# Attention units taken in pairs on the tensor engine, with the work between groups at fixed pairs

## The diff under test

All three engines walk the units in steps of two. PE takes the scores of u and u+1, the turning of u-2, two tiles with v, then the turning of u-1. ACT and DVE keep their order within a unit. The five `choose` operations of a step, on DVE before behind five different units, now come three behind one pair and two behind the next. The turned cluster logits are copied by ACT into a tile `lg_tok` in SBUF, which `choose` reads in place of PSUM. Inverses, shares, one-hot turning and logits have fixed pairs of a step, and some waits change with them.

```diff
@@ -54,13 +54,18 @@
-LATER_CHOICES_AT = (0, 1, 2)
-FIRST_CHOICES_AT = (10, 11)
-SHARES_AT = (0, 3)
-WEIGH_AT = 5
-ONEHOT_AT = 5
-LOGITS_AT = 9
-LOGITS_TURN_AT = 10
+EVEN_X_AT = 0
+ODD_X_AT = 6
+ODD_INVERSE_AT = 0
+EVEN_INVERSE_AT = 6
+ODD_SHARE_AT = 2
+EVEN_SHARE_AT = 8
+CHOICES_AT = {2: (0, 1, 2), 4: (3, 4)}
+WEIGH_AT = 4
+ONEHOT_AT = 6
+LOGITS_AT = 10
+LOGITS_TURN_AT = 0
 CARRY_AT = 1
 EXPERTS_AT = 4
@@ -146,6 +151,7 @@
         kB = [[sb(f"kB{r}{a}", [P, S], F32R) for a in range(2)] for r in range(2)]
         lgT = sb("lgT", [P, HALF])
+        lg_tok = sb("lg_tok", [P, HALF])
         best = sb("best", [P, 4 * T])
         is_best = sb("is_best", [P, 4 * T, C])
         pick = sb("pick", [P, 4 * T, C])
@@ -235,6 +241,7 @@
         lgT_ready = sem("lgT_ready")
         lgT_copied = sem("lgT_copied")
         lg_ready = sem("lg_ready")
+        lg_copied = sem("lg_copied")
         lg_read = sem("lg_read")
         onehot_ready = sem("onehot_ready")
         onehotT_ready = sem("onehotT_ready")
@@ -558,6 +565,11 @@
                 wait_past(act, lg_ready, n)
                 act.activation(lgT[:, :], pv[:, 0 if n == 1 else 1, 0:HALF], ACT.Copy).then_inc(lgT_copied, 1)
+            def copy_lg(n):
+                act.wait_ge(lg_ready, n + 1)
+                wait_past(act, lg_read, n)
+                act.activation(lg_tok[:, :], pv[:, 0 if n == 1 else 1, 0:HALF], ACT.Copy).then_inc(lg_copied, 1)
             def copy_hot(n):
                 act.wait_ge(onehotT_ready, n + 1)
                 for a in range(2):
@@ -594,25 +606,34 @@
             copy_lgT(0)
             copy_lgT(1)
+            copy_lg(0)
+            copy_lg(1)
             act.wait_ge(const_dve, 6)
             copy_hot(0)
-            for u in range(ALL_UNITS + VALUES_LAG):
+            for u in range(0, ALL_UNITS + VALUES_LAG, 2):
                 n, i = u // UNITS, u % UNITS
-                if 0 <= u - TURN_LAG < ALL_UNITS:
-                    copy_left(u - TURN_LAG)
-                if u < ALL_UNITS:
-                    exps(u)
+                for w in (u, u + 1):
+                    if 0 <= w - TURN_LAG < ALL_UNITS:
+                        copy_left(w - TURN_LAG)
+                    if w < ALL_UNITS:
+                        exps(w)
                 if n == 0 and i == WEIGH_AT:
                     act.wait_ge(out_gates_ready, 1)
                     act.activation(out_gates[:, :, :],
                                    pv[:, 1, 0:CT * D].rearrange("p (c e) -> p c e", c=CT)[:, :, 0:BLK],
                                    ACT.Copy).then_inc(out_gates_copied, 1)
+                if i == ODD_INVERSE_AT and n > 0:
+                    widen(2 * n - 1)
+                if i == LOGITS_TURN_AT and 0 < n < STEPS - 1:
+                    copy_lg(n + 1)
+                if i == ODD_SHARE_AT and n > 0:
+                    copy_shares(2 * n - 1)
+                if i == EVEN_INVERSE_AT and n < STEPS:
+                    widen(2 * n)
                 if i == ONEHOT_AT and n + 1 < STEPS:
                     copy_hot(n + 1)
-                if u >= VALUES_LAG and (u - VALUES_LAG) % IN_GROUP == 0:
-                    widen((u - VALUES_LAG) // IN_GROUP)
-                if i in SHARES_AT and n > 0:
-                    copy_shares(2 * (n - 1) + SHARES_AT.index(i))
+                if i == EVEN_SHARE_AT:
+                    copy_shares(2 * n)
                 if i == LOGITS_AT and n + 2 < STEPS:
                     copy_lgT(n + 2)
@@ -697,10 +718,8 @@
                 h, r = n // 2, n % 2
                 part = 0 if n == 1 else 1
                 pe.wait_ge(qk_in[r], 16 * (n // 2 + 1))
-                if n == 2:
-                    pe.wait_ge(out_gates_copied, 1)
-                if n >= 3:
-                    pe.wait_ge(x_ready, 2 * (n - 2))
+                if n >= 2:
+                    pe.wait_ge(shares_copied, 2 * (n - 2) + 1)
                 for g in range(2):
                     for a in range(2):
                         k = 2 * g + a
@@ -716,9 +735,9 @@
             def turn_onehot(n):
                 pe.wait_ge(onehot_ready, n + 1)
-                if n == 1:
-                    pe.wait_ge(lg_read, 2)
-                if n >= 2:
+                if n < 2:
+                    pe.wait_ge(lg_copied, n + 1)
+                else:
                     pe.wait_ge(shares_copied, 2 * (n - 1))
                 view = pv[:, 0 if n else 1, :].bitcast(BF16)
                 for t in range(T):
@@ -768,7 +787,7 @@
                         if n + 1 < STEPS:
                             pe.wait_ge(hot_ready, n + 2)
                     elif n + 2 < STEPS:
-                        pe.wait_ge(lg_read, n + 3)
+                        pe.wait_ge(lg_copied, n + 3)
                 for a in range(2):
                     mm = pe.matmul(pv[a * D:(a + 1) * D, k % 2, 0:HALF], v_tok[n % 2][:, a, j, :],
                                    probT[k % 2][a][:, j, :], start=(j == 0), stop=(j == T - 1), skip_group_check=True)
@@ -777,12 +796,9 @@
             def share(k):
                 pe.wait_ge(wide_ready, k + 1)
-                if k % 2:
-                    pe.wait_ge(x_ready, k)
-                elif k // 2 + 2 < STEPS:
-                    pe.wait_ge(lg_read, k // 2 + 3)
-                else:
-                    wait_past(pe, x_ready, k)
+                wait_past(pe, x_ready, k)
+                if k == 0:
+                    pe.wait_ge(out_gates_copied, 1)
                 for j in range(3):
                     mm = pe.transpose(pv[:, (k + 1) % 2, cols(j)],
                                       inverse_wide[:, 2 * j:2 * j + 2, :].rearrange("p a d -> p (a d)"), ident[:, :])
@@ -794,24 +810,30 @@
             turn_clusters(0)
             turn_clusters(1)
             turn_onehot(0)
-            for u in range(ALL_UNITS + VALUES_LAG):
+            for u in range(0, ALL_UNITS + VALUES_LAG, 2):
                 n, i = u // UNITS, u % UNITS
                 if u < ALL_UNITS:
                     scores(u)
-                if 0 <= u - VALUES_LAG < IN_GROUP * GROUPS:
-                    times_v((u - VALUES_LAG) // T, (u - VALUES_LAG) % T)
+                    scores(u + 1)
                 if 0 <= u - TURN_LAG < ALL_UNITS:
                     turn(u - TURN_LAG)
+                if u >= VALUES_LAG:
+                    times_v((u - VALUES_LAG) // T, (u - VALUES_LAG) % T)
+                    times_v((u - VALUES_LAG) // T, (u - VALUES_LAG) % T + 1)
+                if i == LOGITS_TURN_AT and 0 < n < STEPS - 1:
+                    turn_clusters(n + 1)
+                if 0 <= u + 1 - TURN_LAG < ALL_UNITS:
+                    turn(u + 1 - TURN_LAG)
                 if n == 0 and i == WEIGH_AT:
                     weigh_out_gates()
-                if i in SHARES_AT and n > 0:
-                    share(2 * (n - 1) + SHARES_AT.index(i))
+                if i == ODD_SHARE_AT and n > 0:
+                    share(2 * n - 1)
                 if i == ONEHOT_AT and n + 1 < STEPS:
                     turn_onehot(n + 1)
+                if i == EVEN_SHARE_AT:
+                    share(2 * n)
                 if i == LOGITS_AT and n + 2 < STEPS:
                     clusters(n + 2)
-                if i == LOGITS_TURN_AT and n + 2 < STEPS:
-                    turn_clusters(n + 2)
             pe.wait_ge(const_pool, 9)
             pe.wait_ge(weights_in, 16 * 3)
@@ -986,9 +1008,9 @@
             def choose(n, k):
-                lg = pv[:, 0 if n == 1 else 1, 0:HALF].rearrange("p (m c) -> p m c", c=C)
+                lg = lg_tok[:, :].rearrange("p (m c) -> p m c", c=C)
                 if k == 0:
-                    eng.wait_ge(lg_ready, n + 1)
+                    eng.wait_ge(lg_copied, n + 1)
                     eng.tensor_reduce(best[:, :], lg, AX.X, ALU.max).then_inc(choice_chain, 1)
                 if k == 1:
                     eng.wait_ge(choice_chain, 3 * n + 1)
@@ -1042,22 +1064,24 @@
             eng.wait_ge(const_pool, 3)
             for k in range(5):
                 choose(0, k)
-            for u in range(ALL_UNITS + VALUES_LAG + 1):
+            for u in range(0, ALL_UNITS + VALUES_LAG, 2):
                 n, i = u // UNITS, u % UNITS
-                if u < ALL_UNITS:
-                    cap_scores(u)
-                if 0 <= u - TURN_LAG < ALL_UNITS:
-                    copy_right(u - TURN_LAG)
-                if n == 0 and i < 5:
-                    choose(1, i)
-                if i in LATER_CHOICES_AT and 0 < n < STEPS - 1:
-                    choose(n + 1, 2 + LATER_CHOICES_AT.index(i))
-                if i in FIRST_CHOICES_AT and n + 2 < STEPS:
-                    choose(n + 2, FIRST_CHOICES_AT.index(i))
-                if u >= IN_GROUP and (u - VALUES_LAG) % IN_GROUP == 0 and u - VALUES_LAG < IN_GROUP * GROUPS:
-                    invert((u - VALUES_LAG) // IN_GROUP)
-                if u >= VALUES_LAG + IN_GROUP and (u - VALUES_LAG) % IN_GROUP == 0:
-                    take_x((u - VALUES_LAG) // IN_GROUP - 1)
```

(16 more changed lines are left out.)

## The program it belongs to

```python
# q, k, v: (2, 8, 768, 64) f32; centroids: (8, 16, 64)
q_assign = argmax(einsum('bhsd,hcd->bhsc', q_n, c_n))      # q_n, k_n, c_n: normalised
k_assign = argmax(einsum('bhsd,hcd->bhsc', k_n, c_n))
mask   = q_assign[:, :, :, None] == k_assign[:, :, None, :]
scores = where(mask, (q @ k.T) / 8, -1e9)
attn   = exp(scores - max(scores)); attn /= sum(attn) + 1e-9
x      = attn @ v
# then: gate = sigmoid(causal_conv(x)); y = (gate * (x @ w_val)) @ w_out
# then: per token one expert e of 8: out = p[e] * (relu(y @ w1[e]) @ w2[e])
```

## Where the time went without the edit

| what | value |
|---|---|
| median of 3 runs (lowest, highest) | 593.97 us (593.71, 595.03) |
| the profiled execution: time, span | 594.32 us, 592.6 us |
| PE busy in the span | 551.7 us (93%) |
| DVE, ACT, POOL busy in the span | 360.0, 269.1, 134.3 us |
| stretch 63.60 to 235.00 us (attention): PE busy | 171.00 of 171.40 us, granted clock 1.00 |
| the same stretch: DVE, ACT, POOL busy | 125.97, 112.13, 73.51 us |
| chain that ended last, share by engine | PE 89%, DMA 3%, DVE 3%, issue 2%, ACT 1% |
| PE waits from 14 to 260 us, longest | 4.0 us (`kA`<-`hot`, first step), 3.2 us (one-hot, first step) |
| `choose`: mean of the 1st, 2nd, 4th and 5th operation on DVE | 548, 548, 538, 954 ns |
| `cap_scores` and the right copy on DVE, means | 952 to 954 ns, 556 ns |
| `take_x` on DVE; its 1/sum (two operations) | 530 ns; 160 and 193 ns |

### Its profile

One profiled execution on the slowest core, in us unless ns is written; L12 is line 12 of the kernel. 1 busy time (PEld: TensorE's weight loads), 2 busy tenths in 40 slices (PEclk: granted clock), 3 DMA queues, 4 the chain that ended last, 5 costly groups with the idle time before them and its releaser, 6 DMA issues.

```text
span 592.6 us, 9915 instructions
## 1 busy us (share of the span) xinstructions
PE 551.7 (93%) x3312; PEld 400.6 (68%) x3313; DVE 360.0 (61%) x651; ACT 269.1 (45%) x472; POOL 134.3 (23%) x133
## 2 busy tenths in 40 slices
PE   3599999999999999999999992899999999999995
PEld 1486666666666666655554440899999999999994
DVE  5577777777777776666992530266555556665551
ACT  2376666666656666664323210243333334433330
POOL 1906353544545360000000071000010000000100
PEclk9999999999999999999999997799999999999998
DMA  8743141405060106005950078113554183836551
GB/s 329 237 126 129 46 168 38 178 21 193 3 213 1 55 1 196 2 0 207 284 169 0 2 220 294 37 36 139 198 187 168 47 270 113 279 141 206 192 158 47
DMA packets 34427, 78.96 MB, mean 133 GB/s; under 512 B 4787, under 2 KB 6871, under 8 KB 34392
## 3 DMA queue, kind: packets, MB, share of 16 engines
q1 hardware_dynamic: 29560, 67.48, 34.5%
q0 software_dynamic: 2240, 6.31, 2.8%
q10 hardware_dynamic: 2592, 4.74, 2.4%
HBM read 63.52 MB, written 12.88 MB: 129 GB/s over the span
## 4 chain that ended last, share of the span: by engine, by line
PE 89%; DMA 3%; DVE 3%; issue 2%; ACT 1%; POOL 0%; SPq 0%; POOLq 0%; DVEq 0%; ACTq 0%
PE sq L909 20%; PE pv L773 12%; PE misc L755 12%; PE pv L921 5%; PE pv L922 5%; PE pv L926 5%; PE sq L841 4%; PE sq L828 4%; PE st L828 3%; PE sq L746 3%; PE st L841 3%; PE sq L747 3%; PE st L746 2%; PE st L747 2%; PE misc L899 1%
## 5 line engine op out<-in xcount | busy, mean ns | idle before, releaser
L909 PEld LDWEIGHTS sq<-rowsT,w_sb 128*128 128x128 f32 x1024 | 118.5, 194 | 2.6 <-DVE rowsT L1171 1.3
L909 PE MATMUL sq<-rowsT,w_sb 128*128 128x128 f32 x1024 | 118.8, 278 | 0.9 <-DVE rowsT L1171 0.9
L755 PEld LDWEIGHTS misc<-ident,prob 128*128 128x128 f32 x576 | 62.1, 142 | 55.0 <-ACT prob L580 45.5
L580 ACT ACTIVATE prob<-prob,row_min 128x768 f32<-128x768 f32 x96 | 89.2, 929 | 8.5 <-DVE prob L1016 8.5
L755 PE MATMUL misc<-ident,prob 128*128 128x128 f32 x576 | 84.6, 283 | 0.3 <-DVE probT L1023 0.2
L773 PE MATMUL pv<-probT,v_tok 128*64 128x384 f32 x384 | 82.3, 509 | 0.8 <-ACT probT L572 0.7
L1023 DVE COPY probT<-misc 128x384 f32<-128x384 f32 x96 | 53.4, 556 | 45.2 <-PE misc L755 44.1
L572 ACT ACTIVATE probT<-misc 128x384 f32<-128x384 f32 x96 | 47.0, 489 | 71.3 <-PE misc L755 71.2
L671 ACT ACTIVATE hidden_hi<-sq 128x512 fp32r<-128x512 f32 x32 | 19.1, 597 | 129.7 <-PE sq L909 129.7
L1097 DVE TENSOR_TENSOR w_lo<-w_in,w_hi 128x1024 fp32r<-128x1024 f32 x64 | 74.3, 1220 | 4.3 <-ACT w_hi L640 4.1
L640 ACT ACTIVATE w_hi<-w_in 128x1024 fp32r<-128x1024 f32 x64 | 62.7, 1048 | 13.1 <-DMA w_in<-in_w 5.3
(11 more groups left out here) (163 smaller groups left out, 757.5 us busy)
## 6 DMA issues: line engine op xcount, KB each, us to landing
w_in<-in_w SPq DMA_DIRECT2D x32, 512.0 KB, 4.6
w_sb<-in_w SPq DMA_DIRECT2D x32, 512.0 KB, 3.5
qk<-in_qkT SPq DMA_DIRECT2D x8, 768.0 KB, 4.7
qq<-in_qqT SPq DMA_DIRECT2D x8, 768.0 KB, 5.9
kk<-in_kkT SPq DMA_DIRECT2D x8, 768.0 KB, 7.3
scattered<-blank SPq DMA_DIRECT2D x21, 257.0 KB, 7.2
rows_in<-scattered ACTq DMA_DIRECT2D x18, 257.0 KB, 3.7
v_tok<-in_v SPq DMA_DIRECT2D x16, 192.0 KB, 2.6
```

What stands on the lines that cost most here:

```text
L580: act.activation(p[:, :], p[:, :], ACT.Exp, scale=-1.0, bias=row_min[:, u % KEPT_MIN:u % KEPT_MIN + 1], accum_out=sums[k % 2][:, j:j + 1]) ...
L755: mm = pe.transpose(misc[:, g, cols(j)], prob[u % KEPT][:, cols(3 * g + j)], ident[:, :])
L909: mm = pe.matmul(banks[f // 4][:, (f % 4) * P:(f % 4 + 1) * P], w1_sb[r][:, c, f * P:(f + 1) * P], rowsT[:, c, :], start=(c == 0), stop=(c ...
```

## Forecast, written ahead of the run

PE was taken to bound the attention: 7 to 11 us gained over 44 full pairs, 2 to 5 us lost to DVE bunching, later stages unchanged, sum about -7 us. Predicted 587.0 us, range 582.0 to 592.0.

## On the chip

The kernel now needs 1.4% less time.

The changed kernel takes 584.82 us (median of 4 runs, 584.20 to 589.39) against 594.07 us: 9.25 us less. The ratio estimated from all runs is 0.9857, 95% interval 0.983 to 0.9883; the quotient of the medians is 0.984. The longest of its runs had a lower mean granted clock (0.976, the others 0.983 to 0.985). The profiled execution took 585.17 us, its span is 583.4 us.

What follows compares the result with a forecast made beforehand.

Steps and rivals of the forecast that it cites:

- The sum per pair: PE in the attention: a pair of units, 4.62 us before, was to take 0.16 to 0.25 us less.
- the second tile with v: PE, two tiles with v in a row: the second costs 0.64 us instead of 0.80, so -0.16 us per pair.
- the two steps from scores to v: PE: the 0.27 us step from scores to v disappears twice per pair, about -0.18 us.
- the turning ahead of v: PE: one turning now stands before v and holds PE 0.80 us instead of 0.63, +0.17 us per pair.
- The small gain that was added for the step from v to turning: PE: the step from v to turning, taken once per pair, adds a small gain, given no size of its own.
- 7 to 11 us gained: Attention on PE: the saving per pair over 44 full pairs, -7 to -11 us.
- 2 to 5 us lost: Attention: the second turning waits for a late right copy, 0.3 to 0.8 us per step, 2 to 5 us in all.
- The bunching of the cluster choice on DVE: DVE: three choices behind one pair cost 2.5 us, then two 1.5, atop about 3.2 us regular work; right copy late.
- The way to a slower kernel: One-hot DMA into `qA`, `kA` lands late; PE stands 2 us in seven steps besides DVE stalls, about 600 us; slower 0.10.

## Looking back

### Why the prediction held, and where its terms were off

The forecast was 587 us and faster; measured are 584.82 us against 594.07, 9.25 us less. The main cause is the order on PE: a pair of units visits the work with v once instead of twice, and the second visit had cost about 0.30 us. A pair went from 4.62 to 4.32 us, by distances of starts on PE. With v's two tiles taken apart again and all else kept, a pair took 4.64 us and the kernel 593.14 us (one of its steps was still 0.5 us shorter than in the kernel before, so a small part may belong to the rest of the change); with only the scores apart a pair stayed at 4.34 us. In the kernel before, with its order, one 128-column matmul in place of v's two 64-column ones (half of the product left out) brought a unit from 2.31 to 2.01 us: the price hangs on the 64-column matmuls, not on changes of kind as such (a change from turning to scores costs 0.08 us). The Trainium skill, "TensorEngine Tiling (Array Packing)", section Tiling Modes, says that changing the tiling mode, not merely the tile, drains the engine; these runs fit that, with 0.30 us for a visit, but no run shows the drain itself.

The sum per pair was mis-sized: forecast 0.16 to 0.25 us, measured 0.30. Of its three terms,
- the second tile with v for 0.64 us in place of 0.80 was right (two take 1.44 by starts);
- the scores were said to save 0.18, by the two steps from scores to v alone. They saved 0.26: two units took 2 x 0.88 = 1.76 us and now take 1.50, as the second unit's first matmul also starts 0.18 and no longer 0.26 us before the next;
- the turning ahead of v was said to cost 0.80 in place of 0.63. That price was read where v also stood before the turning; behind scores it is 0.75 us. So this term is +0.12 and not +0.17. The sum -0.16 - 0.26 + 0.12 gives the 0.30. The small gain that was added for the step from v to turning does not show as a term of its own.

The terms of the forecast, 7 to 11 us gained and 2 to 5 us lost, add up to 2 to 9 us less, in the middle 588.5 us; the 587 it gave lies nearer the fast end.

The bunching of the cluster choice on DVE was said to stop PE 0.3 to 0.8 us per step, 2 to 5 us in all. It did not: in the full steps PE shows no wait for a right copy; the one there is (0.9 us) lies among the first units. The step that failed was to add up old durations of operations whose place moves. The third operation had taken 1.37 us beside GpSimd's work for the next step and took 0.56 behind it, so the five cost 2.76 us and not 3.96. That GpSimd is the reason is read from the traces, not tried.

In its stead stood a wait that the forecast did not name: the new copy of the logits on ACT comes behind the widening of the inverse, and the next tile with v waits for it, 0.37 to 0.39 us in six steps, 2.3 us. With the copy moved ahead of the widening the step fell from 28.89 to 28.44 us and the attention ended 2.55 us earlier. The widening was late itself by 0.31 us, behind a small DVE operation on the sums that took 0.65 us in place of 0.16. So errors offset each other: a stall too many and a gain too small on one side, a wait unseen on the other. That the total came within 2.2 us of 587 is in part luck.

The first units gave some back. From the first scores to the first tile with v it took 17.90 us before and 20.76 after, and only 0.79 + 0.57 us of that is the one unit of scores and turning that now stands before it. Without v in between, the second turning waits for the first one's copies (1.0 us for ACT's, three times, and 0.9 us for DVE's once, where the kernel before waited 0.2 us). This is part of the reason why five full steps gained 7.9 us (1.59 each) and all eight only about 10.

The way to a slower kernel, scores that wait for the one-hot rows in each step, did not happen: PE's scores waited for that DMA once, 4.0 us in the first step, as before.

### What to carry to other kernels

Look in the trace for matmuls whose weights use fewer columns than their neighbours', and take the distance of starts across the border both ways and within a run of the same kind; a border crossed less often is worth that price each time. Which of the other kinds stood together made only 0.02 us per pair here, because two small prices (0.08 and 0.09 us) offset each other; price both before you rely on it. Price an edge by a row with the same neighbours on both sides, and don't carry over the duration of an operation whose new place has other company. When work is put at fixed places, look for the engine that now has two operations in line where PE needs only the second.

### What the runs showed of the hardware

One 128-column matmul over 384 f32 columns and a pair of 64-column ones on the two halves of the array stream equally long, 0.64 us; the pair costs 0.16 us more on its own account when it stands alone. The way in costs 0.09 us more behind scores and 0.17 us more behind transposes, and the transposes behind the pair 0.05 us more.

Another narrow operation shows the same edge, the cluster logits with weights of 32 columns. In the kernel with v as one 128-column matmul the six transposes ahead of them hold PE 0.75 us (starts at 158.21 and 158.96 us), as those ahead of the 64-column matmuls do in the changed kernel; with weights of 128 columns behind them it is 0.58 us ahead of the scores and 0.66 us ahead of the turning of the logits.

Two DVE operations with two SBUF inputs, `pick` and `onehot`, were slow where GpSimd was busy; the copies out of PSUM were not. In the kernel before (timeline of DVE and GpSimd):

```profile
144.53 1.83 POOL L480 TENSOR_TENSOR qB<-qq,qA 128x768 fp32r<-128x768 f32 x1
144.94 0.56 DVE L1023 COPY probT<-misc 128x384 f32<-128x384 f32 x1 [0.41 <-PE misc L755]
145.41 1.37 DVE L999 TENSOR_TENSOR pick<-is_best,cluster_no 128x384 f32<-128x384 f32 x1
```

The copy out of PSUM has its usual 0.56 us beside GpSimd's 1.83, while `pick` takes 1.37 us; after, behind GpSimd's last operation, it takes 0.56. Two SBUF inputs are not needed for it: the 128x6 operation on the sums has one, and in the changed kernel it took 0.64 to 0.65 us in six steps beside GpSimd and 0.16 us elsewhere. One of the six ran from 144.13 to 144.78 us, while GpSimd's `qq` operation ran from 143.84 to 144.76. The Trainium skill, "GPSIMD Engine Reference", section Specifications, names such contention with DVE instructions that run in a 2-port perf mode or have two SBUF inputs. `pick` agrees with the second; which mode the operation on the sums ran in, no run shows. No run here moved one of these operations alone, so the cause of their delay (0.8 us for `pick`) is read from the traces and not tried.
